# First pair's scores in three pairs of PSUM banks, keys of the next pair loaded in other slots, batches of 2, 4, 2 and 1 tiles

### What is the reference?

```python
def _attn_ref(q, k, v):
    B, H, S, D = q.shape
    factor = 2
    scale = 1.0 / np.sqrt(D)
    q_pool = q.reshape(B, H, S // factor, factor, D).mean(axis=3)
    scores = scale * np.matmul(q_pool, k.transpose(0, 1, 3, 2))
    scores = scores - np.max(scores, axis=-1, keepdims=True)
    attn = np.exp(scores)
    attn = attn / (np.sum(attn, axis=-1, keepdims=True) + 1e-09)
    return np.matmul(attn, v)
...
    x = np.ascontiguousarray(attn_out.transpose(0, 2, 1, 3)).reshape(B * S, H * D)
    x = _moe_ref(x=x, **moe_kwargs)
    return _moe2_ref(x=x, **moe2_kwargs)
```

### Which lines change?

Pair 0 takes its score banks in turn from three pairs: the two of `s_ps` and the two turning banks, now one tensor `t_pair`. The first turns of keys and queries of pair 0 go to `third_ps` and `pv_ps` instead. In pair 0 the next pair's pieces are turned in slots 2, 4, 5 and 7 (keys A, tails, queries, keys B) instead of 3, 5, 6 and 8 (queries, keys A, tails, keys B), and GpSimd splits the keys A ahead of its first batch and the tails ahead of the second. Filler matmuls (`warm`) are left only in slots after the middle one. In slot 1 of every pair tile 0 is turned ahead of the thirds, and ScalarE waits for that alone. The batches of tiles to merge and normalise are 2, 4, 2 and 1 instead of 3, 3, 2 and 1.

```diff
...
     kq_slots = {3: Q, 5: KA, 6: TAILS, 8: KB}
+    first_kq_slots = {2: KA, 4: TAILS, 5: Q, 7: KB}
     rest_slots = (0, 1, 2)
...
     rest_blocks = key_tiles // len(rest_slots)
-    batches = ((0, 3), (3, 6), (6, 8), (8, 9))
+    batches = ((0, 2), (2, 6), (6, 8), (8, 9))
 
...
         end_factor = sb("end_factor", [P, 1])
-        t_ps = [ctx.enter_context(nc.psum_tensor(f"t_ps{u}", [P, BANK], F32)) for u in range(2)]
+        t_pair = ctx.enter_context(nc.psum_tensor("t_pair", [P, 2, BANK], F32))
+        t_ps = [t_pair[:, u, :] for u in range(2)]
         third_ps = ctx.enter_context(nc.psum_tensor("third_ps", [P, BANK], F32))
...
-            return s in kq_slots and 0 <= at < pairs - 1
+            return s in (kq_slots if at else first_kq_slots) and 0 <= at < pairs - 1
 
...
-            return kq_slots[s]
+            return (kq_slots if at else first_kq_slots)[s]
+
+        def kq_order(n):
+
+            return list((kq_slots if n > 1 else first_kq_slots).values())
+
+        def first_unit(s, c):
+
+            return 2 * s + c
+
+        def score_bank(g, s, c):
+
+            return s_ps[c] if g else (s_ps[0], s_ps[1], t_pair)[first_unit(s, c) % 3]
 
...
-            return (len(kq_slots) + 1) * (n - 1) + piece + (1 if high else 2)
+            before = kq_order(n)[:kq_order(n).index(piece)]
+            return (len(kq_slots) + 1) * (n - 1) + len(before) + (Q in before) + (2 if piece == Q and not high else 1)
 
...
                 if has_third(at, s) and turned_index(at, s) is not None:
-                    low_third_phases += 1
+                    low_third_phases += 2 if s == 1 else 1
                     low_third_count[at, s] = low_third_phases
...
-            return len(kq_slots) * (n - 1) + piece + 1
+            return len(kq_slots) * (n - 1) + kq_order(n).index(piece) + 1
 
...
             for g in range(pairs):
-                normalise(g, 0)
+                if g > 0:
+                    normalise(g, 0)
                 if g + 1 < pairs:
                     split_keys(g + 1, 0, KA, 0, main)
+                if g == 0:
+                    normalise(g, 0)
+                if g == 0:
+                    split_keys(g + 1, 0, TAILS, main, half)
                 normalise(g, 1)
-                if g + 1 < pairs:
+                if 0 < g < pairs - 1:
                     split_keys(g + 1, 0, TAILS, main, half)
...
+                if at == 0:
+                    pe.wait_ge(first_dve_out, 2)
                 if third_before[at, s] is not None:
...
-            def turn_phase(i, thirds, third_done, low_third_phase):
+            def turn_phase(i, thirds, third_done, low_third_phase, tile_first):
 
...
                 for n in range(len(tiles) + count):
-                    if n < count:
-                        third_half(n, 0)
+                    if tile_first:
+                        third = n - 1 if 1 <= n <= count else None
+                        tile = 0 if n == 0 else n - count
                     else:
-                        if n == count and i > 0:
+                        third = n if n < count else None
+                        tile = n - count
+                    if third is not None:
+                        low_third = third_half(third, 0)
+                        if third == count - 1:
+                            low_third.then_inc(low_thirds, 1)
+                    else:
+                        if tile == 0 and i > 0:
                             pe.wait_ge(t_out[0], i)
-                        low_half = tile_half(n - count, 0)
-                        if n == count and thirds:
-                            low_half.then_inc(low_thirds, 1)
+                        low_half = tile_half(tile, 0)
                     if n < len(tiles):
                         high_half = tile_half(n, 1)
+                        if n == 0 and tile_first:
+                            high_half.then_inc(low_thirds, 1)
                         if n == len(tiles) - 1:
...
-                if s > 0 or g > 0:
+                bank = score_bank(g, s, c)
+                if g > 0:
                     pe.wait_ge(exp_done[c], slots * g + s)
+                elif first_unit(s, c) >= 3:
+                    earlier_s, earlier_c = divmod(first_unit(s, c) - 3, 2)
+                    pe.wait_ge(exp_done[earlier_c], earlier_s + 1)
                 if s == full:
...
                         for h in range(2):
-                            last = nc.tensor.matmul(s_ps[c][rows(h), u, 0:part], queries_of[rows(u), rows(h)],
+                            last = nc.tensor.matmul(bank[rows(h), u, 0:part], queries_of[rows(u), rows(h)],
                                                     keys_of[rows(u), h, columns(c)], start=True, stop=True)
...
                     for u in range(2):
-                        last = nc.tensor.matmul(s_ps[c][:, u, 0:part], first_qt[rows(u), s, :],
+                        last = nc.tensor.matmul(bank[:, u, 0:part], first_qt[rows(u), s, :],
                                                 first_kt[rows(u), int(s > full), columns(c)], start=True, stop=True)
...
                         for u in range(2):
-                            last = nc.tensor.matmul(s_ps[c][:, u, 0:part], queries_of[rows(u), t, :],
+                            last = nc.tensor.matmul(bank[:, u, 0:part], queries_of[rows(u), t, :],
                                                     keys_of[rows(u), h, columns(c)], start=(i == 0),
...
                         raw_ready(0, (KB, FIRST_QB)[s])
-                        turn_blocks(t_ps[s], kq_blocks((KB, FIRST_QB)[s]), first_turned)
+                        turn_blocks((third_ps, pv_ps)[s], kq_blocks((KB, FIRST_QB)[s]), first_turned)
                     if m is not None:
...
                     if i is not None:
-                        turn_phase(i, thirds, third_done, low_third_count.get((at, s)))
+                        turn_phase(i, thirds, third_done, low_third_count.get((at, s)), s == 1 and bool(thirds))
                     elif thirds:
                         turn_blocks(third_ps, thirds, third_done)
-                    if at == 0:
-                        warm(pv_ps, 4 if s < 2 or has_kq(at, s) else 8)
+                    if at == 0 and s > full:
+                        warm(pv_ps, 2 if has_kq(at, s) else 4)
                     if at == pairs and 0 <= s - in_chunks < in_chunks:
...
                 dve.wait_ge(s_done[c], slots * g + s + 1)
-                nc.vector.tensor_reduce(lows[:, g % 2, s, c:c + 1], s_ps[c][:, :, 0:part], AX.XY, ALU.max,
+                nc.vector.tensor_reduce(lows[:, g % 2, s, c:c + 1], score_bank(g, s, c)[:, :, 0:part], AX.XY, ALU.max,
                                         negate=True).then_inc(low_done[c], 1)
...
                         dve.wait_ge(first_turned, 4)
-                        nc.vector.tensor_scalar(first_kt[:, 1, 0:main], t_ps[0][:], QUARTER, None,
+                        nc.vector.tensor_scalar(first_kt[:, 1, 0:main], third_ps[:], QUARTER, None,
                                                 ALU.mult).then_inc(first_dve_out, 1)
...
                 act.wait_ge(low_done[c], slots * g + s + 1)
-                nc.scalar.activation(two_halves(probs(g, s)[:])[:, :, columns(c)], s_ps[c][:, :, 0:part],
+                nc.scalar.activation(two_halves(probs(g, s)[:])[:, :, columns(c)], score_bank(g, s, c)[:, :, 0:part],
                                      ACT.Exp, bias=lows[:, g % 2, s, c:c + 1], scale=1.0,
...
                         if s == 1 and at >= 2:
-                            act.wait_ge(low_thirds, low_third_count[at, s])
+                            act.wait_ge(low_thirds, low_third_count[at, s] - 1)
                         exponentials(at, s, 1)
...
                         act.wait_ge(first_turned, 5)
-                        scaled(first_qt[:, full + 1:slots, :].rearrange("p t n -> p (t n)"), t_ps[1][:]).then_inc(
+                        scaled(first_qt[:, full + 1:slots, :].rearrange("p t n -> p (t n)"), pv_ps[:]).then_inc(
                             first_act_out, 1)
...
```

### What did one profiled run look like?

One profiled execution on the slowest core, in us unless ns is written; L12 is line 12 of the kernel. 1 busy time (PEld: TensorE's weight loads), 2 busy tenths in 40 slices (PEclk: granted clock), 3 DMA queues, 4 the chain that ended last, 5 costly groups with the idle time before them and its releaser, 6 DMA issues.

```text
span 1002.8 us, 24575 instructions
## 1 busy us (share of the span) xinstructions
PE 981.1 (98%) x8598; PEld 715.2 (71%) x8598; DVE 702.4 (70%) x1543; ACT 611.1 (61%) x1358; POOL 448.9 (45%) x525
## 2 busy tenths in 40 slices
PE   8899999999999999999999999989999999999997
PEld 5566666666666666557788888877888888888885
DVE  5888888888888889854799998989756324133111
ACT  5788888888888888755733443463855444244221
POOL 4877877777888777632222221161212111111101
PEclk9999999999999999999999999989999999999999
DMA  5544444444444445125000000145766615111100
GB/s 142 132 106 110 110 111 110 108 111 111 114 113 102 108 115 151 26 85 179 22 22 22 22 22 22 63 169 188 260 236 205 222 43 194 51 43 34 44 22 2
DMA packets 102321, 101.59 MB, mean 101 GB/s; under 512 B 50926, under 2 KB 71406, under 8 KB 102064
## 3 DMA queue, kind: packets, MB, share of 16 engines
q1 hardware_dynamic: 96976, 88.07, 30.0%
q0 software_dynamic: 4000, 11.28, 3.5%
q10 hardware_dynamic: 1216, 0.59, 0.2%
HBM read 74.73 MB, written 11.27 MB: 86 GB/s over the span
## 4 chain that ended last, share of the span: by engine, by line
PE 49%; ACT 1%; DVE 1%; issue 0%; DMA 0%; POOL 0%; POOLq 0%; DVEq 0%; ACTq 0%
PE wide_ps L988 10%; PE wide_ps L990 10%; PE wide_ps L989 10%; PE o_ps L990 5%; PE o_ps L988 5%; PE o_ps L989 5%; PE t_ps L1469 2%; PE t_ps L1352 1%; PE wide_ps L1427 1%; DMA x_in<-token_rows,source_rows 0%; PE wide_ps L1487 0%; ACT junk_sq L1884 0%; ACT w_split L1943 0%; DVE x_lo L1743 0%; POOL x_lo L1267 0%
## 5 line engine op out<-in xcount | busy, mean ns | idle before, releaser
L424 POOL TENSOR_SCALAR probs<-probs,shares,recips 128x576 f32<-128x576 f32 x286 | 232.4, 829 | 65.5 <-DVE recips L727 65.5
L886 ACT ACTIVATE probs<-wide_ps,lows 128x576 f32<-128x576 f32 x288 | 211.0, 737 | 57.2 <-DVE lows L701 53.8
L701 DVE TENSOR_REDUCE lows<-wide_ps 128x1 f32<-128x576 f32 x288 | 204.6, 750 | 8.5 <-PE wide_ps L580 4.2
L626 PE MATMUL pv_ps<-pt,values 128*64 128x512 f32 x576 | 155.4, 618 | 0.5 <-DVE pt L734 0.3
L1286 POOL DMA_INDIRECT out<-junk,target_rows x25 | 29.5, 1179 | 253.8 <-ACT junk L2014 253.5
L734 DVE COPY pt<-t_ps 128x512 f32<-128x512 f32 x144 | 99.2, 689 | 45.7 <-PE t_ps L527 42.7
L527 PE MATMUL t_ps<-ident,probs 64*128 64x64 f32 x2304 | 123.8, 227 | 0.2 <-DVE pt L734 0.2
L527 PEld LDWEIGHTS t_ps<-ident,probs 64*128 64x128 f32 x2304 | 104.1, 139 | 22.5 <-issue 17.9
L1837 DVE TENSOR_TENSOR y_lo<-t_ps,y_hi 128x512 fp32r<-128x512 f32 x50 | 32.2, 684 | 92.4 <-ACT y_hi L2007 92.4
L1572 DVE SCALAR_TENSOR_TENSOR junk<-x_rows,emb 128x512 f32<-128x512 f32 x128 | 94.5, 791 | 0.1
L881 ACT COPY pt<-t_ps 128x512 f32<-128x512 f32 x144 | 84.7, 588 | 15.9 <-PE t_ps L527 15.8
(11 more groups left out here) (303 smaller groups left out, 2303.7 us busy)
## 6 DMA issues: line engine op xcount, KB each, us to landing
w_raw_e<-in_moe_w SPq DMA_DIRECT2D x60, 512.0 KB, 5.4
k_raw<-in_k SPq DMA_DIRECT2D x32, 256.0 KB, 2.9
q_raw<-in_q SPq DMA_DIRECT2D x30, 256.0 KB, 4.2
qt_hi<-qx_hi SPq DMA_DIRECT2D x60, 128.0 KB, 2.9
qt_lo<-qx_lo SPq DMA_DIRECT2D x60, 128.0 KB, 2.7
token_rows<-x_rows SPq DMA_DIRECT2D x18, 256.0 KB, 2.0
values<-in_v SPq DMA_DIRECT2D x32, 128.0 KB, 2.7
values<-in_v SPq DMA_DIRECT2D x64, 64.0 KB, 2.7
```

Of the source, the lines that this page charges most:

```text
L424: nc.gpsimd.tensor_scalar(where, where, raises[:, par, s, c:c + 1], recips[:, par, s:s + 1], ALU.mult, ALU.mult).then_inc(norm_done if c e ...
L626: last = nc.tensor.matmul(pv_ps[rows(h), :], values[pair % 2][:, h, j, :], pt[i % 2][:, :, h * main // 2:(h + 1) * main // 2], start=(j == 0),
L701: nc.vector.tensor_reduce(lows[:, g % 2, s, c:c + 1], s_ps[c][:, :, 0:part], AX.XY, ALU.max, negate=True).then_inc(low_done[c], 1)
L886: nc.scalar.activation(two_halves(probs(g, s)[:])[:, :, columns(c)], s_ps[c][:, :, 0:part], ACT.Exp, bias=lows[:, g % 2, s, c:c + 1], scal ...
```

### How long did it take before?

| | us |
|---|---|
| median of 3 runs (1004.81 to 1007.0) | 1006.46 |
| the profiled execution's own time | 1004.82 |
| its span | 1002.8 |
| TensorE matmuls busy (98%) | 981.1 |
| VectorE busy (70%) | 702.4 |
| ScalarE busy (61%) | 611.1 |
| GpSimd busy (45%) | 448.9 |
| GpSimd normalising (L424), 286 instructions, mean 829 ns | 232.4 |
| ScalarE exponentials (L886), 288 instructions, mean 737 ns | 211.0 |
| VectorE maxima (L701), 288 instructions, mean 750 ns | 204.6 |
| a query move (`qt_lo`), from issue to landing, median | 2.7 |
| GpSimd idle before the last pair's third batch | 1.34 |
| TensorE granted clock, as a share of full speed | 0.996 |

### Faster or slower?

Slower: a run takes 2.0% more time than it did.

The changed kernel took 1025.93 us (median of 4 runs, 1025.48 to 1026.12) beside 1005.9 us for the kernel before in the same session: a ratio of 1.0198, 95% interval 1.0181 to 1.0216. It is 20 us slower.

A forecast was written before the change was run, and what follows sets the result against it. TensorE was taken to bound the attention's middle, but not its start, nor once in each pair. 1006.46 - 2.0 (start) - 2.5 (middle) + 0.2 (end) = 1002.2 us, between 999.3 and 1005.4.

The forecast's parts named there:

- the start: First pair: second pair's first scores move from 31.24 us to the last query landing at 29.2 us, gaining 2.0 us.
- slot 1 of the pairs: Middle: turning tile 0 first removes most of ScalarE's wait, 0.18 us a pair in 14 pairs, 2.5 us.
- the last pair: End: second batch has four tiles instead of three, at most some 0.4 us later, counted as 0.2 us.
- the way to the other side: GpSimd's four-tile batch ends late, next pair's first turn waits 0.3 us in 14 pairs: 1008.7 us; slower 0.06.
- The second wait that I named: Middle: the next slot's scores wait for ScalarE's second exponential of slot 1, 4.0 us in 16 waits.

### Why the forecast missed

I forecast 1002.2 us, 0.4% faster, and gave "slower" a chance of 0.06; it came out at 1025.93 us, 2.0% slower. The forecast was 1006.46 us minus 2.0 for the start, minus 2.5 for slot 1 of the pairs, plus 0.2 for the last pair. Below, a slot's length is the time from its multiplication with the values to the next slot's; the merge is VectorE's minimum and subtraction over a batch of tiles.

**The main cause is the one line that sets the batches to 2, 4, 2 and 1 tiles.** With that line alone put back, and all else of the change kept, the kernel took 1000.54 us; with that line alone changed in the kernel before, it took 1033.29 us against 1006.0. It costs about 1.9 us in each pair of heads, in slots 8 and 2, and 2.9 us more at the last pair. The rest of the change is worth 5.4 us of gain with the old batches (1005.9 to 1000.54) and 7.4 with the new ones (1033.29 to 1025.93); in the kernel before with the new batches the second pair's first scores waited until 32.91 us, behind the four-tile batch of the first pair.

**The step that failed first: GpSimd's four-tile batch was held against the wrong deadline.** I asked only whether the nine tiles of a pair would be normalised in time for its first turn, counted 0.2 us for the last pair, and named as the way to the other side a turn that waits 0.3 us a pair (1008.7 us). The batch was indeed the danger, but GpSimd's program has the split of the next pair's key tails behind that batch, and the next pair's first scores wait for this split. In the kernel before the split was ready at 212.39 us and the scores loaded their first weights at 213.00: 0.6 us to spare, and 0.5 to 0.6 in every pair. One more tile of 1.6 us makes it 1.0 us late. Measured: slot 8 grew from 2.88 to 3.85 us, and TensorE idled 11.5 us in 13 waits for that split between 50 and 400 us. Splitting the tails one tile earlier brought slot 8 back to 2.88 us. The first batch's smaller size saved nothing in exchange, since GpSimd then stood 6.2 us waiting for the keys A, whose slot hadn't moved.

**The step that failed second: the merge in slot 1 was priced by ScalarE's work alone.** With a first batch of two tiles the merge moves from slot 2 to slot 1, and I counted only that its raise factors on ScalarE would eat a little of slot 1's gain. What it did was to put VectorE's subtraction of two SBUF operands where GpSimd runs without a gap. The subtraction took 1.52 us, against 0.17 when GpSimd is idle, and slot 2 grew from 2.70 to 3.63 us. Letting GpSimd split the keys B before it adds the queries, with the merge left where it was, brought slot 2 to 2.69 us and the time to 1014.74; merging one slot later did the same (1014.8 us). In its old place the subtraction was held up too, but only 0.45 us, since it came near the end of one GpSimd instruction.

The two losses are not simply additive. With the tails split one tile earlier and nothing else changed the time was 1027.28 us: the microsecond gained in slot 8 brought the subtraction that much earlier to the same point of GpSimd's chain, and it took 2.48 us. With that and the other GpSimd order together it took 1.29 us, slot 2 3.41, and the kernel 1008.4 us, still 7.9 us above the one with the batches put back.

**The start.** I forecast a gain of 2.0 us: the second pair's first scores, released at 31.24 us before, would then wait for the landing of its queries at 29.2 us, which the change would not move. The limit was named rightly (TensorE's wait there ends with the query move), but its time was wrong. I added 2.7 us of landing to the end of the last issue (26.49 us), while the profile counts it from an issue's start, 0.6 us earlier; measured from the end it was 1.84 us (25.20 to 27.04) in the changed kernel and 1.91 (26.39 to 28.30) with the batches put back. In the changed kernel SyncE's run of issues also began 0.8 us earlier and its value issues took 0.5 us less in all (one 0.61 instead of 1.74 us, another 1.28 instead of 0.61). With the batches put back the run did not begin earlier (15.59 us beside 15.40), so the 0.8 us are not explained. The first scores came at 27.04 us, a gain of 4.20, of which 3.46 were left by slot 4; with the batches put back these were 2.94 and 1.97 us (39.68 instead of 41.65). That this last figure is the 2.0 us forecast is luck: the landing was put almost 1 us too late, and as much was lost again by slot 4, in a stretch part of which ran at a lower clock.

**Slot 1.** I counted 0.18 us a pair for turning tile 0 ahead of the thirds. In the changed kernel slot 1 fell from 2.98 to 2.80 us. With the batches put back a whole pair fell by 0.25 us, from 26.12 to 25.87. From pair 1 on that kernel differs from the one before only in this turn order, so the gain is its own, and ScalarE's wait for the turned tile (2.2 us before) is gone from its waits; 13 pairs of 0.25 us give 3.3 us. So the turned tile was rightly named and its size a little small. The second wait that I named, of the next slot's scores for the exponential, fell only from 4.0 to 3.2 us.

**The last pair.** I counted 0.2 us for the larger batch. The distance from the shared tile of pair 14 to that of pair 15 grew by 2.8 us, from 26.41 to 29.25; with the batches put back it was 26.36, with the tails split earlier 26.72, with the merge one slot later 27.72. Which wait makes it up was not followed further.

**The clock** was no term of mine. TensorE's granted clock, by window (start:end us, length, busy of each engine, clock, DMA share, GB/s), in the kernel after:

```profile
20.00:30.00 10.00, 7.53 (x55) 4.56 (x53) 8.24 (x22) 7.25 (x21) 7.90 (x12) 0.96 0.67 167
30.00:40.00 10.00, 8.95 (x105) 6.65 (x101) 7.45 (x15) 7.76 (x21) 9.92 (x13) 0.70 0.34 91
```

Before, these two windows had 9.61 and 6.68 us busy and a clock of 1.00. In the changed kernel TensorE was busy only 7.53 us in the first, with fewer filler matmuls and a wait of 1.48 us; then, from 30 to 36 us, the clock was 0.50 of full speed, the 1.2 GHz level instead of 2.4, and a pair of score matmuls took 0.44 instead of 0.29 us. This lies inside the start's 3.46 us of gain and explains nothing of the loss, which repeats in every pair, with a clock of 1.00 from 60 to 400 us. What the fillers would have given back was not tried.

### What carries over to other kernels?

Before one batch of an in-order engine is made larger, list everything behind it in that engine's program, and for each item who waits for it and with how much to spare: here the consumer with 0.6 us of slack was another pair's scores, not the turn that the batch feeds. Making the batch before it smaller gives nothing back if the engine's next item waits for somebody else. A small VectorE instruction with two SBUF operands that moves to another slot must be priced by what GpSimd runs there, not by its own 0.17 us. When a wait upstream is removed, see what the earlier arrival runs into.

### What did the runs show of the hardware?

A VectorE subtraction of a few columns with both operands in SBUF is held up while GpSimd works. With GpSimd idle it took 0.17 us. At the place of the first batch's merge it took 1.52 us in the changed kernel, 2.48 with the key tails split one tile earlier, 0.31 with the keys B split before the queries are added, and 1.29 with both of these orders, each of the four times ending within 0.03 us of the end of GpSimd's cast of the keys B. The minimum just before it, of the same columns but with one SBUF operand, was not held up: 0.16 us in the changed kernel, at 225.15 us, while GpSimd was adding queries. The Trainium skill, SBUF — State Buffer, section "Who interferes with whom", says that a VectorE instruction with two SBUF inputs contends with a GpSimd instruction that reads SBUF, and its section "Terms" that the port pair they share is held for the full instruction while the loser blocks. These traces agree that it blocks.

I had expected the hold to end with the GpSimd instruction that was running. It didn't: at 2.48 us the subtraction sat out the rest of a normalised tile, the adding of the queries (1.28 us) and the cast (0.67 us). Behind the cast GpSimd waits for its own result, and the next instruction starts only 0.08 us later. At other places of a pair the subtraction was let in after 0.3 to 0.4 us, at the end of one tile in the middle of a run of normalised tiles. That a tile ends and a cast follows does not decide it either: in the changed kernel a subtraction was let in after 0.37 us between the last tile of a batch and the cast of the key tails (64 columns), and with both orders changed it was not let in between the last tile and the cast of the keys B (576 columns). Which boundaries between GpSimd's instructions let VectorE in is left open.
